# Top-k attention with a routed MoE: the last group's third tile selected alone, a mask of one GpSimd pass and one ScalarE pass, scores one place on, first load in halves

### What is the reference?

```python
scores = scale * np.matmul(q, k.transpose(0, 1, 3, 2))
kth = np.partition(scores, -top_k, axis=-1)[..., -top_k:-top_k + 1]     # top_k = 32
scores = np.where(scores >= kth, scores, -1000000000.0)
attn = np.exp(scores - np.max(scores, axis=-1, keepdims=True))
x = (attn / (sum + 1e-09)) @ v                                          # heads side by side: (4, 576, 512)
...
for b in range(B):
    prev_e = -1
    for s in range(S):
        fresh_e = int(np.argmax(logits[b, s]))
        e = fresh_e if s == 0 or local_gate[b, s] < 0.5 or prev_e < 0 else prev_e
        prev_e = e
        out[b, s] = softmax(logits[b, s])[e] * (np.maximum(x[b, s] @ w1[e], 0.0) @ w2[e])
```

### What does the change do?

- In every step GpSimd no longer makes the mask. It multiplies the three thresholds by 2^100 (one number a row), ScalarE computes relu(2^100 * (threshold - score)) into p, and GpSimd subtracts that from the scores in one pass.
- In each step the scores of the second and third tile ahead stand one place earlier on TensorE and ScalarE.
- In the last group the first two tiles are selected side by side and the third one after them alone; the first two are masked as all others, only the third on VectorE. TensorE and ScalarE take the last group's work in another order.
- The first q/k load comes in two halves, the first four tiles of scores wait for the first alone; all early loads are issued from one queue, and VectorE's wait for the constants, with two small copies, stands behind its first six groups.
- The softmax of the gates of the early routing is one step later on VectorE; the early gathers and scatters stand at the end of a step of GpSimd.

```diff
 BIG = 1e9
+STEEP = 2.0 ** 100
 EPS = 1e-9
...
 
-            load_units(0)
+            for t in range(2):
+                part = slice(t * (S + HALF), (t + 1) * (S + HALF))
+                sp.dma_start(qk_sb[:, 0, t, :], qk[0][:, part]).then_inc(qk_in[0] if t else qk_first, 16)
+            sp.dma_start(qk_sb[:, 1, :, :].rearrange("p t s -> p (t s)"), qk[1]).then_inc(qk_in[1], 16)
+            sp.dma_start(id_sb[:, :], ident).then_inc(consts_in, 16)
+            for a in range(2):
+                sp.dma_start(v_sb[:, a, :, :, :].rearrange("p t c d -> p (t c d)"), v[a]).then_inc(v_in[a], 16)
+            sp.dma_start(wg_sb[:, :], wg).then_inc(consts_in, 16)
+            sp.dma_start(small_sb[:, :], small).then_inc(consts_in, 16)
+            sp.dma_start(cand_sb[:, :], cand).then_inc(consts_in, 16)
+            sp.dma_start(tok_sb[:, :, :].rearrange("p n c -> p (n c)"), tokid).then_inc(tok_in, 16)
 
...
                 t = 2 * TPU * r + n
-                if i == 0:
+                first = isinstance(r, int) and r == 0 and a == 0
+                if first and i == 0:
+                    pe.wait_ge(qk_first, 16)
+                if i == (FULL if first else 0):
                     hold(pe, qk_in[a], 16 * (r + 1))
...
                         values(*before(r, k))
+                    ahead(k, 1)
                     slot(r, k, 0)
                     turn(r, GROUP * k)
-                    ahead(k, 1)
+                    ahead(k, 2)
                     if k > 0 or not first:
                         turn_back(*before(r, k))
                     turn(r, GROUP * k + 1)
-                    ahead(k, 2)
                     slot(r, k, 1)
...
             r, k = UNITS // 2 - 1, GROUPS - 1
+            values(r, k - 1)
             turn(r, GROUP * k)
-            values(r, k - 1)
+            turn_back(r, k - 1)
             pe.wait_ge(evac, BIAS + TILES)
             turn(r, GROUP * k + 1, 0, 2)
+            values(r, k, range(GROUP - 1))
             turn(r, GROUP * k + 2, 2, 2)
-            turn_back(r, k - 1)
-            values(r, k, range(GROUP - 1))
             values(r, k, range(GROUP - 1, GROUP))
...
         def _(act):
-            act.dma_start(tok_sb[:, :, :].rearrange("p n c -> p (n c)"), tokid).then_inc(tok_in, 16)
-            act.dma_start(id_sb[:, :], ident).then_inc(consts_in, 16)
-            act.dma_start(small_sb[:, :], small).then_inc(consts_in, 16)
-            act.dma_start(cand_sb[:, :], cand).then_inc(consts_in, 16)
-            act.dma_start(wg_sb[:, :], wg).then_inc(consts_in, 16)
             act.sem_inc(evac, BIAS)
             act.sem_inc(pT_done, BIAS)
             act.sem_inc(oT_done, BIAS)
             act.sem_inc(x_done, BIAS)
             act.sem_inc(p_done, BIAS)
+            act.sem_inc(masked, BIAS)
             act.sem_inc(hT_done, BIAS)
...
                                ps[:, bank:bank + 2, 0:HALF], ACT.Copy, scale=D ** -0.5).then_inc(evac, 1)
+
+            def below(r, n):
+                k, j = divmod(n, GROUP)
+                t = 2 * TPU * r + n
+                act.wait_ge(edge_done, BIAS + t + 1)
+                hold(act, turned, BIAS + t - GROUP + 1)
+                act.activation(p_at(j)[:, 0:S], s_at(n % RING), ACT.Relu, bias=edge[:, k % 2, j:j + 1],
+                               scale=-STEEP).then_inc(masked, 1)
 
...
                     ahead(k, 0)
+                    below(r, GROUP * k)
+                    below(r, GROUP * k + 1)
                     if k > 0 or not first:
                         take_oT(*before(r, k))
                     exponentiate(r, GROUP * k)
+                    ahead(k, 1)
+                    below(r, GROUP * k + 2)
                     slot(r, k, 0)
                     take_pT(r, GROUP * k)
                     exponentiate(r, GROUP * k + 1)
-                    ahead(k, 1)
+                    ahead(k, 2)
                     take_pT(r, GROUP * k + 1)
-                    ahead(k, 2)
                     exponentiate(r, GROUP * k + 2)
...
             r, k = UNITS // 2 - 1, GROUPS - 1
-            for j in range(GROUP):
+            for j in range(GROUP - 1):
+                below(r, GROUP * k + j)
+            take_oT(r, k - 1)
+            for j in range(GROUP - 1):
                 exponentiate(r, GROUP * k + j)
             take_pT(r, GROUP * k)
-            take_oT(r, k - 1)
             take_pT(r, GROUP * k + 1, 0)
+            exponentiate(r, GROUP * k + 2)
+            normalise(r, k - 1)
             take_pT(r, GROUP * k + 2)
-            normalise(r, k - 1)
             take_oT(r, k)
...
             dve.memset(lg_all[:, :], 0.0).then_inc(zeroed, 1)
-            dve.wait_ge(consts_in, 64)
-            dve.tensor_copy(idb_sb[:, :], id_sb[:, :]).then_inc(idb_ready, 1)
-            dve.tensor_copy(lanes[:, :], lane_row)
 
...
                 for k in range(GROUPS):
+                    if isinstance(r, int) and GROUPS * r + k == TILES // GROUP - 1:
+                        break
                     base = CHAIN * (GROUPS * r + k)
                     t0 = 2 * TPU * r + GROUP * k
                     par = k % 2
                     n = 0
-                    hold(dve, masked, BIAS + t0 - GROUP)
+                    hold(dve, edge_done, BIAS + t0 - GROUP)
                     for rnd in range(ROUNDS):
...
 
+            def last_group():
+
+                g = TILES // GROUP - 1
+                base, par, late = CHAIN * g, g % 2, GROUP - 1
+                count = [0]
+
+                def source(j, rnd):
+                    return s_at((TILES - GROUP + j) % (2 * TPU) % RING) if rnd == 0 else work[:, j, :]
+
+                def best(j, rnd):
+                    dve.max(top[:, par, j, rnd, :], source(j, rnd)).then_inc(chain, 1)
+                    count[0] += 1
+
+                def strike(j, rnd):
+                    dve.match_replace(work[:, j, :], top[:, par, j, rnd, :], source(j, rnd), NEG).then_inc(chain, 1)
+                    count[0] += 1
+
+                dve.wait_ge(evac, BIAS + TILES)
+                for j in range(GROUP):
+                    best(j, 0)
+                for rnd in range(ROUNDS - 1):
+                    for j in range(late):
+                        dve.wait_ge(chain, base + count[0] - 1)
+                        strike(j, rnd)
+                    for j in range(late):
+                        dve.wait_ge(chain, base + count[0] - 1)
+                        best(j, rnd + 1)
+                    if rnd == 0:
+                        reciprocals(g - 2, par)
+
+                strike(late, 0)
+                for rnd in range(1, ROUNDS):
+                    dve.wait_ge(chain, base + count[0])
+                    best(late, rnd)
+                    dve.wait_ge(chain, base + count[0])
+                    if rnd < ROUNDS - 1:
+                        strike(late, rnd)
+
+                dve.wait_ge(turned, BIAS + TILES - GROUP)
+                dve.tensor_scalar(p_at(late)[:, 0:S], source(late, 0), top[:, par, late, ROUNDS - 1, 7:8], -BIG,
+                                  ALU.is_lt, ALU.mult).then_inc(last_masked, 1)
+                dve.wait_ge(added, BIAS + TILES - 1)
+                dve.wait_ge(last_masked, 1)
+                dve.tensor_tensor(p_at(late)[:, 0:S], p_at(late)[:, 0:S], source(late, 0), ALU.add).then_inc(added, 1)
+                reciprocals(g - 1, 1 - par)
+                reciprocals(g, par)
+
             steps = [0]
...
                 elif (k, rnd) == (2, ROUNDS - 1):
-                    weigh(c, 1)
                     codes = ps[low, 6:8, :].rearrange("p b n -> p (b n)")[:, 0:S]
...
                                              op1=ALU.mult).then_inc(early_placed, 1)
+                    weigh(c, 1)
                 elif (k, rnd) == (4, 0):
...
             largest(0, True)
+            dve.wait_ge(consts_in, 64)
+            dve.tensor_copy(idb_sb[:, :], id_sb[:, :]).then_inc(idb_ready, 1)
+            dve.tensor_copy(lanes[:, :], lane_row)
             with dve.Fori(1, ROUND0) as r:
                 largest(r, False)
             largest(ROUND0, False)
-            with dve.Fori(ROUND0 + 1, UNITS // 2) as r:
+            with dve.Fori(ROUND0 + 1, UNITS // 2 - 1) as r:
                 largest(r, False)
-
-            dve.wait_ge(added, BIAS + TILES - GROUP)
-            for j in range(GROUP):
-                n = 2 * TPU - GROUP + j
-                dve.wait_ge(turned, BIAS + TILES - 2 * GROUP + j + 1)
-                dve.wait_ge(chain, CHAIN * (TILES // GROUP) - GROUP + j + 1)
-                dve.tensor_scalar(p_at(j)[:, 0:S], s_at(n % RING), top[:, (GROUPS - 1) % 2, j, ROUNDS - 1, 7:8], -BIG,
-                                  ALU.is_lt, ALU.mult).then_inc(masked, 1)
-                dve.wait_ge(masked, BIAS + TILES - GROUP + j + 1)
-                dve.tensor_tensor(p_at(j)[:, 0:S], p_at(j)[:, 0:S], s_at(n % RING), ALU.add).then_inc(added, 1)
-            for k in range(2):
-                reciprocals(UNITS // 2 * GROUPS - 2 + k, k)
-
```

(61 more changed lines are left out.)

### Where does the old version spend its time?

One profiled execution on the slowest core, in us unless ns is written; L12 is line 12 of the kernel. 1 busy time (PEld: TensorE's weight loads), 2 busy tenths in 40 slices (PEclk: granted clock), 3 DMA queues, 4 the chain that ended last, 5 costly groups with the idle time before them and its releaser, 6 DMA issues.

```text
span 1010.0 us, 16010 instructions
## 1 busy us (share of the span) xinstructions
PE 791.0 (78%) x3938; PEld 445.9 (44%) x3939; DVE 762.0 (75%) x1624; ACT 419.4 (42%) x914; POOL 613.7 (61%) x557
## 2 busy tenths in 40 slices
PE   2566666766766766567998889878888999999996
PEld 1343433434433443354554545545454444444442
DVE  5999999999999999899999999999944111111110
ACT  2445555544545555434565565656540111111111
POOL 0878887787878788568888888888812111101111
PEclk7667686676667577657999999999989999999998
DMA  3081001010101104010146145254135155454500
GB/s 122 1 352 65 20 31 49 2 48 13 36 13 35 48 0 142 1 48 22 60 178 235 55 183 219 81 205 184 57 146 188 51 190 208 189 195 162 232 22 27
DMA packets 17498, 103.98 MB, mean 103 GB/s; under 512 B 2638, under 2 KB 5198, under 8 KB 13328
## 3 DMA queue, kind: packets, MB, share of 16 engines
q1 hardware_dynamic: 10560, 57.68, 15.3%
q10 hardware_dynamic: 3024, 34.21, 8.6%
q0 software_dynamic: 3840, 11.28, 3.2%
HBM read 93.72 MB, written 10.75 MB: 103 GB/s over the span
## 4 chain that ended last, share of the span: by engine, by line
DVE 35%; PE 29%; issue 27%; POOL 3%; ACT 2%; DVEq 2%; DMA 1%; ACTq 0%; POOLq 0%
DVE top L978 19%; DVE work L986 13%; PE ps L681 10%; PE ps L686 10%; POOL p_sb L1277 2%; DVEq L200 2%; PE ps L522 1%; PE ps L403 1%; PE ps L670 1%; PE ps L432 1%; PE ps L514 1%; DMA wg_sb<-in_wg 1%; POOL p_sb L1280 1%; PE ps L662 1%; ACT p_sb L767 1%
## 5 line engine op out<-in xcount | busy, mean ns | idle before, releaser
L1277 POOL TENSOR_SCALAR p_sb<-s_sb,top 128x576 f32<-128x576 f32 x141 | 314.5, 2231 | 92.4 <-DVE top L978 89.2
L978 DVE MAX8 top<-work 128x8 f32<-128x576 f32 x432 | 302.4, 775 | 0.0
L403 PE MATMUL ps<-id_sb,p_sb 128*128 128x128 f32 x720 | 134.6, 331 | 184.6 <-ACT p_sb L767 184.6
L1280 POOL TENSOR_TENSOR p_sb<-p_sb,s_sb 128x576 f32<-128x576 f32 x141 | 198.6, 1409 | 26.2 <-POOL p_sb L1277 25.4
L986 DVE MATCH_REPLACE8 work<-top,work 128x576 f32<-128x576 f32 x288 | 213.8, 773 | 0.0
L403 PEld LDWEIGHTS ps<-id_sb,p_sb 128*128 128x128 f32 x720 | 99.0, 169 | 231.5 <-issue 231.5
L1174 DVE TENSOR_SCALAR moe<-ps 128x512 f32<-128x512 f32 x30 | 20.8, 692 | 193.3 <-PE ps L681 193.3
L393 PE MATMUL ps<-qk_sb 64*128 64x288 f32 (+1 forms) x640 | 140.5, 578 | 6.8 <-DMA qk_sb<-in_qk 5.9
L775 ACT ACTIVATE pT_sb<-ps 128x640 f32<-128x640 f32 x144 | 101.4, 704 | 104.7 <-PE ps L403 102.2
L767 ACT ACTIVATE p_sb<-p_sb,nmax 128x576 f32<-128x576 f32 x144 | 110.9, 770 | 79.4 <-POOL p_sb L1280 78.5
L432 PE MATMUL ps<-pT_sb,v_sb 128*64 128x64 f32 (+5 forms) x1152 | 123.5, 378 | 8.7 <-ACT pT_sb L775 8.7
(11 more groups left out here) (155 smaller groups left out, 678.2 us busy)
## 6 DMA issues: line engine op xcount, KB each, us to landing
w_sb<-in_w SPq DMA_DIRECT2D x16, 2048.0 KB, 12.6
w_sb<-in_w ACTq DMA_DIRECT2D x16, 2048.0 KB, 10.6
qk_sb<-in_qk SPq DMA_DIRECT2D x16, 864.0 KB, 4.6
v_sb<-in_v SPq DMA_DIRECT2D x16, 320.0 KB, 2.9
x_dram<-x_sb SPq DMA_DIRECT2D x2, 1024.0 KB, 5.8
x_dram<-x_sb SPq DMA_DIRECT2D x2, 768.0 KB, 4.6
x_dram<-x_sb SPq DMA_DIRECT2D x2, 256.0 KB, 2.4
wg_sb<-in_wg ACTq DMA_DIRECT2D x1, 292.0 KB, 8.1
```

The lines of the kernel that those rows point to most:

```text
L403: mm = pe.transpose(ps[:, bank + c // 4, (c % 4) * P:(c % 4 + 1) * P], p_at(n % GROUP)[:, c * P:(c + 1) * P], id_sb[:, :])
L978: dve.max(top[:, par, j, rnd, :], src).then_inc(chain, 1)
L1277: pool.tensor_scalar(p_at(j)[:, 0:S], s_at(n % RING), top[:, k % 2, j, ROUNDS - 1, 7:8], -BIG, ALU.is_lt, ALU.mult).then_inc(masked, 1)
L1280: pool.tensor_tensor(p_at(j)[:, 0:S], p_at(j)[:, 0:S], s_at(n % RING), ALU.add).then_inc(added, 1)
```

### How long did it take before?

| | before |
|---|---|
| median of three executions | 1017.45 us (1014.45 to 1017.72) |
| profiled execution, its own time | 1011.88 us |
| its span | 1010.0 us |
| busy: PE, VectorE, GpSimd, ScalarE | 791.0, 762.0, 613.7, 419.4 us |
| mean granted TensorE clock | 0.849 of full |
| VectorE MAX8 x576 | 775 and 770 ns each |
| VectorE MATCH_REPLACE8 x432 | 773 and 770 ns each |
| GpSimd mask, 128x576 (L1277) | x141, 2231 ns each |
| GpSimd sum, 128x576 (L1280) | x141, 1409 ns each |
| ScalarE exponential, 128x576 (L767) | x144, 770 ns each |

### What was expected?

VectorE was taken to set the pace through the attention. Start about 3.7 us, middle about 7.5 and end about 4 made 15 us less, with 1.5 kept for new waits: 1004.0 us, range 998 to 1011.

### What happened to the run time?

New time over old: 0.9886, so faster.

The changed kernel took 1003.96 us in the median of four executions (1003.48 to 1004.28), the kernel before 1016.73 beside it (1014.45 to 1017.72): a ratio of 0.9886, 95% interval 0.9857 to 0.9916, so 12.8 us less. The profiled execution took 1003.76 us with a span of 1002.0.

The account below looks back on a forecast made before the run.

Parts of the forecast that it names:

- VectorE's waits (7.5 us): Middle of the attention: waits for the logits' exponential, GpSimd's mask and most of those for ScalarE's scores go, about 7.5 us.
- the end (4 us): From the last selection to the late routing: third tile selected alone, two tiles already through, about 4 us gained.
- the one for the start: Kernel start: third MAX8 2.7 us earlier without the constants' wait, half load up to 1.3 us more; about 3.7 us.
- 1.5 us had been kept back for new waits: Whole kernel: 1.5 us of the 15 us summed gain held back for waits the change might add.
- The wait of 3.8 us for the exponential of the early logits: Middle: VectorE's 3.8 us wait goes, since the softmax of the gates comes a step later.
- the lighter mask buys nothing in the steps: Attention groups: VectorE sets the pace with 21 passes a group unchanged, so less GpSimd mask time gains nothing a group.
- The step that failed in the middle: Middle: VectorE's 3.0 us behind GpSimd's mask go, and most of the 2.5 us behind ScalarE's earlier-placed scores.
- the term of 5.5 us: Middle: VectorE's waits of 3.0 us behind GpSimd's mask and 2.5 us behind ScalarE's scores, the latter mostly, go.
- Selecting the third tile alone: Last group: its passes follow one another with no other tile between, so selection ends some 1.5 us later.
- the mask and sum of one tile: Last group, behind the last selection: mask and sum of one tile take 1.3 us instead of 3.75.
- the part behind the last sum would shrink from 10.9 to 7.5 us: Last sum to late routing: about 7.5 instead of 10.9 us, since two tiles are already through.
- The rival: Groups: ScalarE's added 2.3 us delays scores, VectorE idles about 0.8 us in 20 groups; 1022 us, slower by over 0.3%: 0.05.

### Why the prediction came out right, and where its steps were off

The forecast was 1004.0 us (998 to 1011) and the median was 1003.96 us: the direction and the size were right. The closeness is partly luck. The terms for VectorE's waits (7.5 us) and for the end (4 us) were too large, the one for the start too small, 1.5 us had been kept back for new waits, and what the place of the scores gives was hardly in the sum.

The main cause is VectorE's own stretch, as argued: it starts its selection passes earlier and waits less, while a group without waits takes 14.5 us in both kernels. Between two profiled executions of the kernel before and the changed one, of 1017.06 and 1005.08 us, spans 11.9 us apart, 4.3 us lie before the end of the third MAX8 (13.55 to 9.25) and 6.7 us between there and the last group (706.63 to 699.92); all that follows gives 0.9. In the other pair, of 1011.88 and 1003.76 us, it is 4.3, 4.5 and a loss of 0.8: its execution of the kernel before is a fast one, and only 8.0 of the 12.8 us are seen in it.

Put back one at a time, the old places of the scores cost 4.4 us in the median, the old start 2.6, the gates' softmax 2.2, the old mask 2.1, the old last group 1.3; that is 12.6 together, beside 12.8 measured for the whole in the first timing. The agreement is partly chance: the 4.4 are from a later series, in which the whole came to 10.6 (1015.06 and 1004.45), and the parts overlap, since the old last group also brings a loop turn back and the old mask costs what it does in the new last group. By the spread of the executions each of these is uncertain by one or two us, the gates' and the last group's by as much as they are.

The start was estimated at 3.7 us and gave 4.3: TensorE's first scores began at 4.18 instead of 5.87 us, and VectorE no longer waits for the constants. Right, and a little undersized. With the old start back 3.5 us of it were still there at the last group, and 2.6 in the median.

The wait of 3.8 us for the exponential of the early logits was to go, and went; with that one part put back a wait of 4.35 us was there again. The step was right, but not all of it was gained. The three groups between whose passes VectorE routes the first half of the tokens took 60.0 us before and 58.0 in the changed kernel, so 2.0 of the 3.8. VectorE's short routing passes there took 15.0 us instead of 13.3. One of 128x72 took 1.32 us instead of 0.23 beside GpSimd's subtraction and ended 0.10 us after it, one more took 0.97 instead of 0.31. With the old mask they took 13.1 us and the three groups 56.1. The prediction held that the lighter mask buys nothing in the steps; it left out where GpSimd's passes come to lie beside VectorE's short ones.

The step that failed in the middle is the one that took 3.0 us behind GpSimd's mask, and most of 2.5 us behind ScalarE's scores, for waits that a lighter mask and earlier scores would remove. Of the six waits of VectorE ahead of a group's first pass, 7.0 us with one that the trace puts down to no engine, four are turns of VectorE's loops. In the kernel before they stand at 187.36, 276.31, 556.10 and 645.12 us, pairs that are 89 us or six groups apart, which is one turn, and take 1.4 to 1.7 us each, whatever was to be waited for: the trace names GpSimd, ScalarE or nothing at the same place in different executions.

What the traces' records show at these places is a fetch of instructions. At each of the 36 turns in the eleven traces the idle time lies ahead of the loop's counter instruction, which waits for no semaphore; VectorE's two semaphore waits come behind it and are through within 0.3 us. At 35 of the turns an 8 KB transfer on the DMA queue of kind "instruction" begins 0.4 to 0.8 us before the last pass ends and 1.8 to 2.3 us before the counter instruction. At the one turn of 3.37 us it began 1.2 us after the last pass had ended, some 1.9 us later than at the others, and the wait was 1.9 us longer. That the turn waits for this transfer is read from these times; no run changed the loops' code to prove it.

The changed kernel still has three of these turns, 4.8 us together. The fourth went since the last turn was taken out of the loop, for another reason than the mask; with the old last group it came back with 1.60 us. What was truly a wait for scores was 0.77 us in that trace. So the term of 5.5 us gave 2.1 against the profile it was read from (7.0 us of such waits before, 4.8 after). Of the 6.7 us between the two slower profiles 1.9 are the one long turn of 3.37 us, which the change did nothing about and which no other of the eleven profiles has.

What the prediction undervalued is the place of the scores. With only the scores put back in their old places the kernel took 1008.85 us instead of 1004.45, and its ten executions spread over 7.7 us (1005.33 to 1013.00); the changed kernel's four beside it spread over 3.8. An execution of 1008.86 us shows four short waits of VectorE for scores beside the last expert tiles, 1.96 us together, and the last group's last sum 1.9 to 3.4 us later than in the changed kernel, where TensorE and ScalarE were still at the group before. The profile of the kernel before that the sum was read from (1011.88 us, median 1016.7) hardly shows this. Where the executions of 1010 to 1013 us lose their time was not seen in a trace.

The end was estimated at 4 us and gave 0.5 to 1.7. From the last group's first MAX8 to the late routing (of the second half of the tokens) the kernel before took 29.2 and 30.1 us, the changed one 28.6 and 28.5. Selecting the third tile alone cost 0.7 us more (1.5 were allowed), the mask and sum of one tile cost 1.6 us at best (1.3 were expected, and 3.75 was the cost of three), 3.1 where GpSimd's sum of the second tile was late. The step that failed is that the part behind the last sum would shrink from 10.9 to 7.5 us because two tiles are through: it took 11.8 and 10.1 us, the first of them with TensorE's granted clock at 0.50 up to 733.4 us and the second at 1.00. ScalarE took the third tile's exponential only after the copy of the second tile's transpose, 3.1 us after the sum was there, and TensorE turned that tile only after the values of the first two. With these exchanged, four places in the two streams, the stretch took 7.2 us at a granted clock of 1.00 and the kernel 999.79 us, 4.7 less than the changed kernel beside it. So the tiles were early and the instruction streams were not in the order to use it.

The lighter mask gives nothing in the steps, as predicted, and costs 1.9 us beside the early routing: with the old mask back VectorE reached the last group that much earlier. The 2.1 us that it is worth in the whole can only come from the last group, where with the old mask VectorE, done with the third tile's mask, waited 4.7 us for GpSimd's sum of the second tile (0 and 1.3 in the changed kernel's two profiles).

The rival, that ScalarE with 2.3 us more a group would make VectorE idle, did not come: ScalarE went from 419.4 to 509.9 us busy, and no wait of VectorE for scores is left outside the start and the loop turns. With the mask on ScalarE and the scores in their old places short ones came, 2.0 us together in one execution and none in the other.

### What carries over to other kernels?

A wait that recurs at one period of a loop belongs to the loop's turn, whatever releaser the trace writes beside it; take such waits out of what a lighter neighbour can give, and count turns instead. Taking one engine's long passes away also moves its other passes: look at which short passes of the pacing engine they now lie beside. When one engine sets the pace, read the order of the followers' streams behind its last instruction before putting a number on work that becomes ready earlier: here four exchanged places were worth 4.7 us, and the restructured last group 1.3. Compare profiles of executions near the median: one well below it may lack just the waits that a change in order removes.

### What did the runs show of the hardware?

- A turn of a VectorE loop cost 1.4 to 2.0 us of idle time in each profiled execution, once 3.4, with the passes on either side back to back; at each of the 36 an 8 KB transfer on the queue of kind "instruction" began 1.8 to 2.3 us before the loop's counter instruction. The Trainium skill (Advanced Engine Details and Errata, Control Flow Timing) gives about 108 ns for a compare-and-branch; these traces show over ten times that at a turn.
- TensorE's granted clock behind the last selection differs between executions of one kernel: 0.50 for the first 6.7 us behind the last sum in one (0.64 in the mean of the stretch), 1.00 in the other, with the same five transposes in 1.30 or 0.74 us. In both it had been idle for 1.49 us, waiting for an exponential, just before. The Trainium skill (TensorE: Matmul & The Clock Gate, What's actually happening) says of the start of a kernel that the number of matmuls at the low clock varies between its runs; these two profiles show such a difference in the middle of one.
- ScalarE's mask pass over 128x576 took 771 ns, as its exponential (770), and GpSimd's subtraction of two tensors 1422 ns, as its addition before (1409), while its mask with a threshold a row had taken 2231.
- VectorE's short routing passes were longer when GpSimd ran its subtraction of two 128x576 tensors: one of 128x72 with two tensors read took 1.32 us beside it and 0.23 without, another 0.97 and 0.23, and both ended within 0.10 us of the subtraction's end. MAX8 and MATCH_REPLACE8 kept their pace of 14.5 us a group.
